# Attention blocks placed ahead of turns, w1's splits later, another order of loads in the opening, fewer idle products in the end

**Trace summary.** The page is one execution under the profiler, slowest core; times in us unless marked ns, Lnnn a source line. Parts: engine busy times, 40 slices in busy tenths (PEclk is TensorE's granted clock), DMA queues, the critical chain, the costliest instruction groups (busy, mean ns, idle before and its releaser), DMA issues.

```text
span 839.5 us, 17396 instructions
## 1 busy us (share of the span) xinstructions
PE 809.5 (96%) x7119; PEld 615.2 (73%) x7119; DVE 380.4 (45%) x794; ACT 271.0 (32%) x579; POOL 59.1 (7%) x82
## 2 busy tenths in 40 slices
PE   8988999999999999999999999999999999999994
PEld 6667767877877777787787787787778777776442
DVE  5836535444454445543544545443543334332203
ACT  5537333423332323323332333232322222212103
POOL 2001010201010010202010101001000000000100
PEclk9999999999999999999999999999999999999997
DMA  9796303030303030023003030302000320229995
GB/s 190 192 285 218 65 14 59 9 64 16 58 1 70 9 66 1 21 57 65 3 9 64 15 58 1 72 8 52 1 16 8 126 110 1 76 84 382 355 382 226
DMA packets 125335, 73.65 MB, mean 88 GB/s; under 512 B 104768, under 2 KB 116032, under 8 KB 124224
## 3 DMA queue, kind: packets, MB, share of 16 engines
q1 hardware_dynamic: 122992, 71.44, 29.4%
q10 hardware_dynamic: 2256, 1.03, 0.5%
HBM read 63.01 MB, written 4.72 MB: 81 GB/s over the span
## 4 chain that ended last, share of the span: by engine, by line
PE 85%; DMA 4%; SPq 4%; DVE 2%; ACT 2%; issue 1%; ACTq 0%; DVEq 0%
PE ph L1795 11%; PE ph L1797 10%; PE ph L1796 10%; PE ph L1806 7%; PE po L1820 6%; PE po L1795 5%; PE po L1843 5%; PE po L1797 5%; PE po L1796 5%; PE po L1806 4%; PE pair L1701 3%; PE pc L1729 2%; DMA v<-in_moe_w_dram 2%; PE pc L1735 2%; DMA w_raw<-in_moe_w_dram 2%; PE pair L1711 1%
## 5 line engine op out<-in xcount | busy, mean ns | idle before, releaser
L1435 DVE TENSOR_SCALAR h_tok<-ph,pn 128x512 f32<-128x512 f32 x127 | 95.3, 751 | 171.7 <-PE ph L1797 171.1
L1795 PE MATMUL ph<-w_hi,x_hi 128*128 128x512 f32 x384 | 164.6, 429 | 2.7 <-ACT fT L1145 1.5
L1797 PE MATMUL ph<-w_lo,x_hi 128*128 128x512 f32 x384 | 151.2, 394 | 0.0
L1145 ACT ACTIVATE fT<-ph 128x512 f32<-128x512 f32 x129 | 76.7, 597 | 228.2 <-PE ph L1806 228.2
L1796 PE MATMUL ph<-w_hi,x_lo 128*128 128x512 f32 x384 | 150.1, 391 | 0.0
L1795 PEld LDWEIGHTS ph<-w_hi,x_hi 128*128 128x128 f32 x384 | 72.3, 188 | 19.9 <-issue 4.4
L1797 PEld LDWEIGHTS ph<-w_lo,x_hi 128*128 128x128 f32 x384 | 72.0, 188 | 16.8
L1795 PE MATMUL po<-w_hi,x_hi 128*128 128x512 f32 x192 | 81.1, 422 | 0.0
L1806 PEld LDWEIGHTS ph<-ident,h_tok 128*128 128x128 f32 x512 | 59.7, 140 | 29.2 <-issue 11.0
L1796 PEld LDWEIGHTS ph<-w_hi,x_lo 128*128 128x128 f32 x384 | 72.7, 189 | 10.2
L1806 PE MATMUL ph<-ident,h_tok 128*128 128x128 f32 x512 | 78.8, 277 | 0.4 <-DVE h_tok L1435 0.4
(11 more groups left out here) (285 smaller groups left out, 1049.1 us busy)
## 6 DMA issues: line engine op xcount, KB each, us to landing
v<-in_moe_w_dram SPq DMA_DIRECT2D x16, 1536.0 KB, 8.8
w_raw<-in_moe_w_dram SPq DMA_DIRECT2D x16, 768.0 KB, 7.1
w<-in_moe_w_dram SPq DMA_DIRECT2D x4, 1536.0 KB, 8.4
q_in<-in_q_dram SPq DMA_DIRECT2D x48, 96.0 KB, 2.6
v_in<-in_v_dram SPq DMA_DIRECT2D x48, 96.0 KB, 2.6
k_in<-in_k_dram SPq DMA_DIRECT2D x47, 96.0 KB, 2.6
f_in<-in_f_logit_dram SPq DMA_DIRECT2D x46, 96.0 KB, 2.6
x_raw<-yT SPq DMA_DIRECT2D x40, 72.0 KB, 2.2
```

Of the source, the lines that this page charges most:

```text
L1145: a.activation(fT[k % F_RING][:].rearrange("p j t -> p (j t)"), h_bank[ORDER.bank["I", n]][:], ACT.Copy).then_inc(f_taken, 1)
L1435: d.tensor_scalar(h_tok[ORDER.slot[n]][:], h_bank[ORDER.bank["H", n]][:], 0.0, pn[:, i, e:e + 1], ALU.max, ALU.mult).then_inc(h_taken, 1)
L1795: t.matmul(bank, xh, w_hi[c][:, kk, :], start=(kk == 0), stop=False)
L1797: mm = t.matmul(bank, xh, w_lo[c][:, kk, :], start=False, stop=(kk == KT - 1))
```

**Old kernel.**

| | before |
|---|---|
| median of 3 runs | 842.0 us |
| the profiled execution's own time | 841.26 us |
| its span | 839.5 us |
| TensorE busy | 809.5 us (96%) |
| VectorE, ScalarE, GpSimd busy | 380.4, 271.0, 59.1 us |
| mean granted clock | 0.995 |
| TensorE busy in 45 to 60 us, in 60 to 75 us, in 75 to 90 us | 11.68, 13.68, 13.12 us of 15 |
| share of the transfer engines in those stretches | 0.90, 0.93, 0.36 |
| TensorE busy in 130 to 700 us | 569.60 us of 570 |
| longest transfer in the chain of waits at the end (v) | 19.54 us, from 799.75 us |

**Reference program.**

```python
# attention: B, H, S, D = 4, 8, 768, 48
f = 1.0 / (1.0 + np.exp(-f_logit))
for t in range(S):
    state = f[:, :, t, :, None] * state + np.einsum('bhd,bhe->bhde', k[:, :, t], v[:, :, t])
    y[:, :, t] = np.einsum('bhd,bhde->bhe', q[:, :, t], state)
x = y.transpose(0, 2, 1, 3).reshape(B * S, H * D)          # 3072 x 384
# first mixture: E, F = 4, 1024
p = domain_probs / (domain_probs.sum(-1, keepdims=True) + 1e-09)
for e in range(E):
    out += p[:, e:e + 1] * (np.maximum(x @ w1[e], 0.0) @ w2[e])
# second mixture: 8 experts, 32 slots
logits = out @ phi
d = softmax(logits, axis 0); c = softmax(logits, axis 1)
slot_input = d.T @ out
slot_out[e] = np.maximum(slot_input[e] @ v1[e], 0.0) @ v2[e]   # per expert, 4 slots each
return c @ slot_out
```

**Modification.** In the opening SyncE loads q and k of quad 3, and expert 1's w2, ahead of the gates of quad 4 and v of quad 3. The splits of w1's chunks 3 to 7 come one to three steps later, and none is left in the second and third part of unit 5. In each unit the steps S, P and Y, which came after the last chunk with its turns, stand now between that chunk's hidden products (and the adding of a group) and its turns. One idle product follows each of three second products in the end, instead of three.

```diff
 FILL = {
-    5: ("t0 t1 p0 t2 v0 p1", "t3 v1 p2", "t4 w3.0 v2 p3 w3.1", "t5 w3.2 v3 p4 w4.0 t6 v4 w4.1 p5 w4.2", "t7 v5 p6 w5.0 v6 p7 w5.1 v7 w5.2"),
-    6: ("1 w6.0 w6.1", "w6.2 1", "1 w7.0 w7.1 w7.2 1", "", "1"),
+    5: ("t0 t1 p0 t2 v0 p1", "t3 v1 p2", "t4 v2 p3", "t5 v3 p4 w3.0 t6 v4 w3.1 p5 w3.2", "t7 v5 p6 w4.0 v6 w4.1 p7 w4.2 v7"),
+    6: ("1 w5.0 w5.1", "w5.2 1 w6.0 w6.1 w6.2", "1 w7.0 w7.1 w7.2 1", "", "1"),
...
-    def chunk():
+    def chunk(block=()):
...
         if h >= len(FIRST):
             if turned[0] - added[0] == GROUP_J:
                 add_group()
+        steps.extend(block)
+        if h >= len(FIRST):
             for _ in range(2):
                 if turned[0] - added[0] < GROUP_J and turn_order[turned[0]] in done and turn_order[turned[0]] != n:
                     turn_one()
...
-        fill(p[0])
-        if u % 2 and m + 2 < UNITS // 2:
-            steps.append(("G", m + 2, None))
-        steps.append(("S", u, None))
-        steps.append(("P", u, None))
+        block = [("G", m + 2, None)] if u % 2 and m + 2 < UNITS // 2 else []
+        block += [("S", u, None), ("P", u, None)]
         if u % PER_HALF:
-            steps.append(("Y", u - 1, None))
+            block.append(("Y", u - 1, None))
+        fill(p[0], block)
         fill(p[1])
...
-        fill(p[2])
-        if u % PER_HALF == PER_HALF - 1:
-            steps.append(("Y", u, None))
+        fill(p[2], [("Y", u, None)] if u % PER_HALF == PER_HALF - 1 else [])
...
                 if u == 3:
                     load_v(2)
                     next_gates(3)
+                    next_kq(3)
                     sp.dma_start(phi_sb[:], phi.rearrange("(k p) s -> p k s", p=P)).then_inc(phi_in, 16)
                     load_w2(0)
+                    load_w2(1)
+                    next_gates(4)
+                    load_v(3)
+                    return
...
                 if u == 3:
-                    for e in range(1, E):
+                    for e in range(2, E):
                         load_w2(e)
...
                 if what == "second" and GROUP <= x < E2 - 1:
-                    keep_busy(bST, 3)
+                    keep_busy(bST, 1)
```

More of the change, by code:

```diff
@@ L129, in chunk, with chunks, fill @@
         begun[0] += 1
[L131 to L139, removed]
+    def chunks(count, block=()):
+        count = min(count, TILES * CHUNKS - begun[0])
+        for k in range(count):
+            chunk(block if k == count - 1 else ())
+        if not count:
+            steps.extend(block)
+    def fill(what, block=()):
+        words = what.split()
+        for k, w in enumerate(words):
             if w.isdigit():
-                chunks(int(w))
+                ends = k == len(words) - 1
+                chunks(int(w), block if ends else ())
+                if ends:
+                    return
             elif w == "X":
```

**Predicted.** The prediction took TensorE, busy for 96% of the span, to bound the kernel. From 842.0 us it took 2.8 us for the opening and 1.5 us for the middle, nothing for the end: 837.7 us, range 834.2 to 841.8.

**After the run.** Run time went down by 0.68%.

The changed kernel takes 836.3 us (median of 4 runs, 835.92 to 836.76), against 841.65 us of the kernel before on the same chip. The ratio is 0.9932, with a 95% interval of 0.9917 to 0.9947: 5.35 us faster. The profiled execution has a span of 834.2 us, 5.3 us under that of before.

A forecast was written before the change was run, and what follows sets the result against it.

The forecast's parts named there:

- 2.8 us of the opening: Opening: 3.0 us of waits for w2 and roughly 1 us of short waits go, 1.2 us given back; net 2.8 us.
- 1.5 us of the middle: Middle: attention block first removes a 0.17 us seam in about 27 units, 4.6 us at most; net 1.5 us.
- nothing of the end: End: last second product waits 0.38 us for its v2 behind three idle products; fewer move nothing, unless the clock falls.
- two waits of TensorE for w2: Opening: 1.88 us for expert 1's w2 and 1.13 us for a copy of turned w2; both, 3.0 us, should go.
- about 1 us of shorter waits: Opening: short waits for copies and for a late q should go, roughly another 1 us.
- The first wait: Opening: TensorE's 1.88 us wait for expert 1's w2 should go, as that load is sent ahead of two small loads.
- The second: Opening: 1.13 us wait for a copy of turned w2, laid to ScalarE standing in chunk 3's split, should go.
- The 1.2 us given back: After the opening: later w2 landings and three chunks of splits moved into the next unit cost 1.2 us.
- two thirds: Middle: a hidden product then meets the scores directly; two thirds of at most 4.6 us estimated to come back there.
- the forecast's way to a slower kernel, by a halved clock: End: granted clock halves, 6 us of products take twice as long, opening gives only 2 us: 846 us; slower: 0.12.

The follow-up runs named there:

- lone outputs alone: Kernel before with only the lone outputs blocks (last unit of each half) ahead of the turns, scores blocks staying behind them: 840.78 us, ratio 0.9999.

**Why the prediction was right, and where it missed.**

The forecast was 837.7 us, with a range of 834.2 to 841.8 us, and faster: 836.3 us was measured. It split the gain into 2.8 us of the opening, 1.5 us of the middle and nothing of the end.

**The main cause.** The gain has two parts of nearly the same size. The order of the attention blocks gives 2.80 us: with that order alone the stretch from the turn of unit 6's q to the first product with the turned accumulators falls from 705.54 to 702.74 us, the changed kernel's own figure, and the kernel takes 838.92 us (ratio 0.9968). The loads and the splits give the other part, and only jointly: together 839.96 us against 842.21 us, 2.25 us (ratio 0.9972), alone 1.0022 and 1.0006. By itself the new order of loads gets TensorE 2.3 us ahead of the trace of before, and the split of w1's chunk 3 takes this back at once, since ScalarE stands for 3.39 us until that chunk lands. The Trainium skill, "TensorE: Matmul & The Clock Gate", section "Architectural detail: the array is 16× 32×32, not 1× 128×128", says that ScalarE's and VectorE's queues are strictly first in, first out; the traces agree: VectorE stood 3.28 us for its half of that same split, its copy of a product that TensorE had finished by 65.34 us started only after it, at 70.22 us, and TensorE stood 2.58 us for this copy.

**The opening: the size nearly held, in part by luck.** The prediction put 3.0 us on two waits of TensorE for w2, 1.88 us for expert 1's load and 1.13 us for a copy, which it laid to ScalarE's place in chunk 3's split. It added about 1 us of shorter waits and took off 1.2 us that moved splits would cost later: 2.8 us. Between the two traces the opening is 2.27 us shorter. The first wait went. The second stands in the changed kernel with 1.13 us, and with the later splits alone too. The row of before named its releaser, VectorE's copy of turned w2, and VectorE had come from the scaling of k and q:

```profile
66.80 0.76 DVE L1299 TENSOR_TENSOR qd<-qd,q_in 128x192 f32<-128x192 f32 x1
...
67.95 0.69 DVE L1416 COPY w2T<-ph 128x512 f32<-128x512 f32 x1
```

ScalarE's row just above TensorE's, with a start only 0.09 us earlier, was read as the cause because it stood there. What the splits' place does is let the lead pass. The 1.2 us given back failed too. At that turn of w2 the changed kernel leads by 2.42 us, counted from the turn of unit 3's q, and at the turn of unit 6's q still by 2.27 us; unit 6 then takes 20.87 us against 20.89 us. The prediction moved three chunks of splits into unit 6, but two of them stood there before, and only chunk 5 joins. So 1.13 us counted too much and about 1 us taken off too much nearly cancelled.

The sizes came from a single trace, too. The wait for expert 1's load is 1.88, 0.72, 0.57, 0.86 and 1.18 us in the five traces with the old order of loads: the one that the prediction read is the longest. A wait ahead of the first turn of w2 falls with it, from 0.60 to 1.31 us in those five to 0.19 us in the five with the new order. Traces with neither edit take 42.06, 42.51, 42.77 and 43.19 us for the opening (block order alone, before, lone outputs alone, one idle product alone), those with both 40.24 to 40.85 us: the difference of the means is 42.63 - 40.68 = 1.95 us, and a single trace is good to about half a microsecond here.

**The middle: the mechanism held, one term was missing.** A seam is the time that a change from one kind of product to the next costs. The prediction said that a turn costs 0.17 us more ahead of scores than ahead of a hidden product, and that two thirds of that would come back where hidden products meet the scores: 1.5 us over about 27 units. With the order of the blocks alone the stretch falls by 2.80 us. Scores blocks gave 2.80 - 1.31 = 1.49 us of it, over 25 units. The two thirds were an estimate that came out by more than the seam it named: 0.09 us comes back where hidden products meet the scores, 0.05 us at the turn, which takes 0.41 us behind outputs and not 0.36 us, and 0.03 us is won at the first hidden product, which starts its next 0.31 us and not 0.34 us later. That leaves 0.06 us for each block. But the diff moves another kind of block too, the outputs of the last unit of each half from the second on, and these seven the prediction put at nothing: moved alone they shorten the stretch by 1.31 us, in a timing that can't tell it from nothing (0.9999, 0.9985 to 1.0014). Their seam is the dearer one. In the kernel before:

```profile
384.16 1.92 PE L1843 MATMUL po<-h_tok,d_tok 128*32 128x512 f32 x16
386.01 0.66 PE L1806 MATMUL ph<-ident,h_tok 128*128 128x128 f32 x4
386.60 0.65 PE L1729 MATMUL pc<-masked,v_in 128*48 128x128 f32 x8
```

and in the changed kernel, where the outputs come straight behind the slots' products:

```profile
380.28 1.92 PE L1853 MATMUL po<-h_tok,d_tok 128*32 128x512 f32 x16
382.13 0.64 PE L1739 MATMUL pc<-masked,v_in 128*48 128x128 f32 x8
...
383.36 0.66 PE L1816 MATMUL ph<-ident,h_tok 128*128 128x128 f32 x4
383.77 0.47 PE L1805 MATMUL ph<-w_hi,x_hi 128*128 128x512 f32 x1
```

The turn ahead of outputs takes 0.59 us from start to start, ahead of a hidden product 0.41 us, and outputs behind the slots' products cost nothing extra (1.85 us to the next start in both). The cross-check was the changed kernel with the outputs of every unit put back behind the turns, and the scores left ahead of them: the same work, 844.52 us, with 7.59 us more in this stretch.

**The end: as forecast in the traces, with one case open.** It said that fewer idle products move nothing unless the clock falls. With one idle product alone the kernel took 841.78 us (ratio 1.0004), and the granted clock stayed at 1.00 with TensorE idle for 1.5 to 1.6 us ahead of each of the last two second products; so the forecast's way to a slower kernel, by a halved clock, did not come about. (It was put at 846 us; with the middle's 1.5 us taken off as well its own terms give 842.0 - 2 - 1.5 + 6 = 844.5 us.) What it did not see is a limit of its own argument: with three idle products the second products come every 3.40 us and have little slack, and where the first products take 8.37 us instead of 6.68 us, that leaks 1 us into the end. Three traces with three idle products show it, 56.2 to 56.5 us against 55.2 to 55.3 us. One idle product absorbs it in the changed kernel's trace. The run made to show this loss, the changed kernel with three idle products, had the shorter first products in its trace and took 836.96 us, so how much of the 5.35 us this is stays open. The two parts alone multiply to 0.9968 x 0.9972 = 0.9940 against 0.9932, within their intervals.

**What to carry to other kernels.**

When TensorE is busy throughout, its busy time still holds seams: list which kind of product follows which, take the distance between starts for each pair, and count every kind of block that an edit moves. An earlier load is worth nothing when an engine that takes its work in order still stands for a later one, so look for the next wait on a load in every queue between the load and the bottleneck, and move both. The length of a wait on a load is one draw: here it was 0.57 to 1.88 us in five traces with the same order of loads, so read several before a forecast counts on it. A wait's cause is the releaser that its own row names, not the row beside it.

**What the runs showed of the hardware.**

A change between kinds of product costs TensorE time, and the price depends on both sides. From start to start, in medians over the stretch from 95 to 784 us of the kernel before: four plain fp32 turns (128 rows by 128 columns) take 0.36 us ahead of a hidden fp32r product, 0.49 us ahead of the turns of q, 0.53 us ahead of scores (64 rows) and 0.59 us ahead of outputs (48 columns). What stands ahead of the turn counts too: ahead of a hidden product it takes 0.36 us behind a hidden product, and 0.41 us behind the slots' products or the adding of a group, and in the changed kernel behind outputs. A hidden product, 0.23 us among its like, takes 0.32 us ahead of scores in the changed kernel. The weight load shows it in the kernel before, where it starts with its product and not ahead of it:

```profile
418.32 0.58 PEld L1806 LDWEIGHTS ph<-ident,h_tok 128*128 128x128 f32 x4
418.55 0.60 PE L1806 MATMUL ph<-ident,h_tok 128*128 128x128 f32 x4
...
419.08 0.41 PEld L1701 LDWEIGHTS pair<-qT,kT 64*128 64x128 f32 x6 [0.17 <-issue]
```

The turn's weights load 0.23 us ahead of it; those of the scores load only as the scores start, after 0.17 us in which the loader stood. The Trainium skill, "TensorEngine Tiling (Array Packing)", section "Key Properties", says that a change of tiling mode, and not of the tile alone, drains the engine. The change from a turn to scores or outputs agrees with it. But a turn of h_tok ahead of the turns of q, both of 128 rows by 128 columns, costs 0.13 us more than one ahead of a hidden product, so it isn't the whole of it, and the rest is open.

The first products of the end have two forms, 6.68 and 8.37 us for the same 120 records, at a granted clock of 1.00. In the longer one a stretch of the weight loads comes in fours with 0.21 us of "issue" between them. In the changed kernel, behind the first twelve:

```profile
787.28 0.22 PEld L1972 LDWEIGHTS ph<-v,slotT 128*32 128x32 f32 x4 [0.21 <-issue]
787.70 0.22 PEld L1972 LDWEIGHTS ph<-v,slotT 128*32 128x32 f32 x4 [0.21 <-issue]
788.13 0.22 PEld L1972 LDWEIGHTS ph<-v,slotT 128*32 128x32 f32 x4 [0.21 <-issue]
```

Eight such gaps make up the 1.7 us. Four of the ten traces have the longer form. What sets them off was not found. The trace of the changed kernel with three idle products, which differs from it only behind these products in the program, has the other form, so it may differ from execution to execution.
